# Probability tiles transposed four behind the scores instead of three, six buffers for them, and the product with v in one batch per group

## The edit

LAG goes from 3 to 4: the transposes of a tile, the copies out of `turn` and what follows come one tile later behind the scores. RING, the number of buffers for probabilities, negated maxima, row sums and inverses, goes from 4 to 6. Both parts of a group's product with v are issued one behind the other, in the turns with s % 6 equal to 4, and ScalarE's copy of the result (`copy_pv`) moves by a turn. The choice of clusters has its first two parts in one turn and ends a turn earlier. The transposed output weights no longer have a tile of their own but lie in `w2_in`, and the first load of w2 waits until they have been used.

```diff
-LAG = 3
+LAG = 4
 CONST_DVE = 10
-RING = 4
+RING = 6
...
-CHOOSE_AT = [3, 4, 5, 6, 7]
+CHOOSE_AT = [3, 3, 4, 5, 6]
 ONEHOT_AT = 8
...
-        w_outT_sb = sb("w_outT_sb", [P, CT, DM])
...
+        w_outT_sb = w2_in[:, 0:CT, :]
...
+            sp.wait_ge(out_gates_ready, 1)
             load_w2(0)
...
-                if s >= TILES and s % 6 == 0:
-                    copy_pv(s // 6 - 2)
+                if s >= 11 and s % 6 == 5:
+                    copy_pv((s - 11) // 6)
                 if s >= LAG:
                     copy_probT(s - LAG)
...
-            for s in range(NTILE + 6):
+            for s in range(NTILE + 7):
...
-                if s >= 9 and s % 6 in (3, 5):
-                    times_v(s // 6 - 1, (s % 6 - 3) // 2)
+                if s >= 10 and s % 6 == 4:
+                    for part in range(2):
+                        times_v((s - 10) // 6, part)
...
             def invert(k):
                 m = 2 * k % RING
                 eng.wait_ge(exp_done, 2 * k + 2)
-                if k >= 2:
-                    eng.wait_ge(prob_ready, 2 * k - 2)
+                if k >= RING // 2:
+                    eng.wait_ge(prob_ready, 2 * k - RING + 2)
...
-                if n + 1 < STEPS and i in CHOOSE_AT:
-                    choose(n + 1, CHOOSE_AT.index(i))
+                for part in range(5):
+                    if n + 1 < STEPS and i == CHOOSE_AT[part]:
+                        choose(n + 1, part)
```

## What the kernel has to compute

```python
q_assign = np.argmax(np.einsum('bhsd,hcd->bhsc', q_n, c_n), axis=-1)
k_assign = np.argmax(np.einsum('bhsd,hcd->bhsc', k_n, c_n), axis=-1)
mask = q_assign[:, :, :, None] == k_assign[:, :, None, :]
scores = scale * np.matmul(q, k.transpose(0, 1, 3, 2))
scores = np.where(mask, scores, -1000000000.0)
scores = scores - np.max(scores, axis=-1, keepdims=True)
attn = np.exp(scores)
attn = attn / (np.sum(attn, axis=-1, keepdims=True) + 1e-09)
return np.matmul(attn, v).astype(np.float32)
```

## Where the time went without the edit

| | us |
|---|---|
| time, median of 3 runs | 627.94 (627.52 to 630.17) |
| the profiled execution's own time | 628.02 |
| its span | 626.3 |
| TensorE matmuls busy | 544.8 (87%) |
| TensorE weight loads busy | 408.7 (65%) |
| VectorE busy | 349.3 (56%) |
| ScalarE busy | 287.0 (46%) |
| GpSimd busy | 202.5 (32%) |
| granted TensorE clock, mean | 0.980 |

### One profiled run, no edit

One profiled execution on the slowest core, in us unless ns is written; L12 is line 12 of the kernel. 1 busy time (PEld: TensorE's weight loads), 2 busy tenths in 40 slices (PEclk: granted clock), 3 DMA queues, 4 the chain that ended last, 5 costly groups with the idle time before them and its releaser, 6 DMA issues.

```text
span 626.3 us, 9662 instructions
## 1 busy us (share of the span) xinstructions
PE 544.8 (87%) x3264; PEld 408.7 (65%) x3265; DVE 349.3 (56%) x591; ACT 287.0 (46%) x488; POOL 202.5 (32%) x209
## 2 busy tenths in 40 slices
PE   2779888797989797888999999199999999999995
PEld 1666556555555565555555444199999999989994
DVE  3185656666666756555699260044464754565641
ACT  3376656666666666655432411033343533344330
POOL 6476656665666565433000016001000010000010
PEclk9989999999999999999999999589999999999998
DMA  8404040302204010530491009601638245738451
GB/s 296 151 2 128 25 127 25 93 36 54 99 27 126 27 25 27 165 131 2 143 310 35 2 7 309 188 18 34 232 111 272 68 170 172 250 112 269 166 165 45
DMA packets 32121, 72.65 MB, mean 116 GB/s; under 512 B 4531, under 2 KB 6615, under 8 KB 32088
## 3 DMA queue, kind: packets, MB, share of 16 engines
q1 hardware_dynamic: 27256, 61.19, 30.6%
q0 software_dynamic: 2240, 6.31, 2.6%
q10 hardware_dynamic: 2592, 4.74, 2.3%
HBM read 57.23 MB, written 12.88 MB: 112 GB/s over the span
## 4 chain that ended last, share of the span: by engine, by line
PE 74%; POOL 9%; issue 8%; DMA 4%; DVE 3%; ACT 1%; SPq 1%; POOLq 0%; ACTq 0%
PE s L873 19%; PE pvm L755 11%; POOL prob L472 7%; PE s L792 7%; PE turn L740 7%; PE s L805 6%; PE turn L886 5%; PE turn L890 5%; PE turn L885 5%; PE s L731 4%; PE s L732 3%; POOL kB L441 2%; DMA gate_w<-in_gates 2%; PE pvm L863 1%; DMA scattered<-y_row,slot_i 1%
## 5 line engine op out<-in xcount | busy, mean ns | idle before, releaser
L960 DVE TENSOR_REDUCE neg_max<-s 128x1 f32<-128x768 f32 x96 | 91.4, 953 | 88.5 <-PE s L732 87.4
L472 POOL TENSOR_SCALAR prob<-prob,inverse 128x768 f32<-128x768 f32 x96 | 86.1, 908 | 114.0 <-DVE inverse L970 114.0
L873 PEld LDWEIGHTS s<-rowsT,w_sb 128*128 128x128 f32 x1024 | 119.2, 195 | 2.7 <-DVE rowsT L1099 1.4
L873 PE MATMUL s<-rowsT,w_sb 128*128 128x128 f32 x1024 | 119.5, 279 | 1.0 <-DVE rowsT L1099 1.0
L740 PE MATMUL turn<-ident,prob 128*128 128x128 f32 x576 | 82.0, 279 | 35.5 <-POOL prob L472 34.8
L740 PEld LDWEIGHTS turn<-ident,prob 128*128 128x128 f32 x576 | 65.7, 142 | 52.7 <-POOL prob L472 49.3
L568 ACT ACTIVATE prob<-s,neg_max 128x768 f32<-128x768 f32 x96 | 86.4, 900 | 21.0 <-DVE neg_max L960 21.0
L509 POOL DMA_INDIRECT out<-rows_out,tags x16 | 15.8, 985 | 213.3 <-DVE rows_out L1125 213.3
L658 ACT ACTIVATE hidden_hi<-s 128x512 fp32r<-128x512 f32 x32 | 19.1, 598 | 129.0 <-PE s L873 129.0
L731 PE MATMUL s<-kA,qA 128*128 128x384 f32 x192 | 75.5, 393 | 1.9 <-DMA kB<-hotT 1.9
L562 ACT ACTIVATE probT<-turn 128x384 f32<-128x384 f32 x96 | 47.1, 491 | 63.7 <-PE turn L740 63.0
(11 more groups left out here) (137 smaller groups left out, 634.4 us busy)
## 6 DMA issues: line engine op xcount, KB each, us to landing
w_in<-in_w SPq DMA_DIRECT2D x32, 512.0 KB, 4.9
w_sb<-in_w SPq DMA_DIRECT2D x32, 512.0 KB, 3.4
qk<-in_qkT SPq DMA_DIRECT2D x8, 768.0 KB, 4.5
kk<-in_kkT SPq DMA_DIRECT2D x8, 768.0 KB, 6.0
scattered<-blank SPq DMA_DIRECT2D x21, 257.0 KB, 7.2
rows_in<-scattered ACTq DMA_DIRECT2D x18, 257.0 KB, 3.7
v_tok<-in_v SPq DMA_DIRECT2D x8, 384.0 KB, 3.3
qB<-hotT SPq DMA_DIRECT2D x16, 96.0 KB, 2.1
```

The costliest lines, as they stand in the source:

```text
L472: pool.tensor_scalar(prob[m][:, :], prob[m][:, :], inverse[:, m:m + 1], 1.0, ALU.mult, ALU.mult).then_inc(prob_ready, 1)
L873: mm = pe.matmul(banks[f // 4][:, (f % 4) * P:(f % 4 + 1) * P], w1_sb[r][:, c, f * P:(f + 1) * P], rowsT[:, c, :], start=(c == 0), stop=(c ...
L960: eng.tensor_reduce(neg_max[:, m:m + 1], s_ring[j % 2][:, :, 0:HALF], AX.XY, ALU.max, negate=True).then_inc(max_ready, 1)
```

## Measured

Faster: a run takes 6.2% less time than it did.

The changed kernel took 589.1 us (588.23 to 589.56) beside 627.73 us of the kernel before in the same rounds: ratio 0.938, 95% interval 0.935 to 0.941, a saving of 38.6 us. The forecast was 609 us with a range of 599 to 622.

The account below looks back on a forecast made before the run. TensorE paces attention, stopped mostly by waits for GpSimd's probabilities. Groups of six tiles go from 17 to about 15.7 us: 16 x 1.3 = 21 us saved, less 2 us at the ends, giving 609 us, range 599 to 622.

Parts of the forecast that it names:

- Where the wait was: Attention: TensorE's transposes at L740 wait 30.6 us in 35 places for GpSimd's probabilities; one more tile of lag removes it.
- what comes back: Attention: the single transpose buffer and two score buffers give back about 1.2 us a group in new waits.
- a ceiling of 40 us: Attention: the most to be saved, waits of 30.6 + 5.2 us, with the first and last tiles up to 40 us.
- TensorE's work: Attention: work stays the same, with TensorE busy 14.5 us per group of six tiles, of which v is 4.3.
- The prediction's own terms: Attention, per group: about 10.2 us outside the batch with v; VectorE needs 10.8 and ScalarE 11.0 us of work.
- The ends: Start and end of attention: 2 us taken off the 21 us saved over 16 groups.
- The onehot: Attention: TensorE's transposes wait 5.2 us for the onehot; choosing a tile earlier should remove most of it.
- The strongest way to the other side: Attention: the batch starves VectorE and ScalarE throughout; tiles between take 2.15 us, a group 17.2 us, the kernel 632 us.

## Afterwards

### Why the prediction was wrong

**Main cause.** The time fell from 627.7 to 589.1 us because TensorE no longer waits for probabilities whose inverse VectorE had put behind the row maximum of newer scores. Between 64 and 264 us these waits went from 24.8 us in 29 places to none listed, those for the onehot from 5.2 us to none, and TensorE's busy share there from 84% to 96%. The direct evidence is the kernel before with only that order swapped (inverse first, row maximum second): 591.5 us, 35 of the 38.6 us, with no longer lag, no more buffers, no batch and no earlier choice. The onehot's wait went with the swap too.

How long the inverse was held up shows in the kernel before. VectorE was through with its copy at 185.25 us, and the exp of the pair had ended at 185.73. But next in VectorE's order stood a row maximum whose scores came only at 187.68, so the inverse began at 188.56, 2.8 us after that exp's end:

```profile
184.69 0.56 DVE L977 COPY probT<-turn 128x384 f32<-128x384 f32 x1 [0.64 <-PE turn L740]
...
185.53 0.20 ACT L568 ACTIVATION_READ_ACCUMULATOR prob<-s,neg_max 128x1 f32 x1
...
188.56 0.16 DVE L968 TENSOR_SCALAR inverse<-row_sum 128x2 f32<-128x2 f32 x1
```

**Where the wait was: right.** The prediction read the held-up inverse from the timeline and said that a tile more of lag makes the wait vanish. It vanished. What it did not say is that the lag is one of three cures. A product with v placed in an even turn, between that row maximum and the transposes that need the inverse, covers the wait too: the kernel before with both parts one turn later took 602.5 us. With the lag alone put back to 3 the changed kernel took 600.4 us, so four behind instead of three is worth 11 us on top of the rest. These shares overlap and do not add: swap, shift and lag all remove the same wait.

**The batch as such: little.** Put into one batch in an odd turn, with all else as before, the product with v changed nothing in the time (628.2 us, ratio 1.001, 0.999 to 1.003), though steps at the full clock took 33.5 instead of 34.1 us. Split into two parts in even turns, the changed kernel took 595.0 us, 5.9 us more than with one batch. Once a step TensorE then waits up to 1.5 us at the first scores, most likely for the transfer of the onehots, which the whole batch otherwise covers.

**The step that failed: what comes back.** The sum had a ceiling of 40 us, which was about right (attention gave 38.2 us). It then took half of it away: VectorE and ScalarE were said to cover only part of the batch, having one tile's work queued, so that new waits of 1.2 us a group would leave a group at 15.7 us. Measured were 14.59 us. Two terms were off. TensorE idles 0.55 us a group, not 1.2: of the 1.1 us in a step of two groups 0.7 are for copies out of the single transpose buffer, 0.4 for the next step's logits, and none is listed for the score buffers. And TensorE's work did not stay the same: it was 14.0 us a group and not 14.5. Together they are the 1.1 us between 15.7 and 14.59, or 18 us in 16 groups. Why the work fell is open. One batch in place of two parts does not explain it: TensorE's busy time is 13.9 us a group in the changed kernel with v in two parts, and 14.1 us in the kernel before with the swap, also two parts.

**Why the engines kept up.** The prediction's own terms did not give its 1.2 us. VectorE had 10.8 us of work a group and ScalarE 11.0, and 10.2 us remained between batches; one tile's work under the batch, a sixth, takes off 1.8 us and leaves 9.0 and 9.2 us, which fit. The trace bears that out. During the batches at 134.49 and 148.96 us of the changed kernel VectorE worked for 2.0 and 2.9 us, the second with part of the choice behind its tile, and was then idle for 3.02 and 2.08 us before the next row maximum; ScalarE worked for 2.1 us in each. Of VectorE's 11.3 us a group and ScalarE's 10.8 (22.65 and 21.53 us in a step) 8.9 and 8.7 us are left for the 14.59 - 4.09 = 10.5 us between batches. So idle time of these two in the batch does not come back as a wait of TensorE.

**The ends.** The prediction took 2 us off for them, about right: 16 groups of 17.06 - 14.59 us would be 39.5 us, and attention gave 38.2. The first result came 5.4 us earlier (copied at 51.1 and not 56.5 us), since the waits stood in the first group too and its product now ends a turn earlier. But the last two copies lie 11.6 us apart, and 8.0 before.

**The onehot: right in size, incomplete in cause.** The earlier choice was said to remove most of 5.2 us, and none of it is listed any more. With the late choice put back the changed kernel took 596.2 us, 7 us more, so this small line of the change is a real part of its gain. But with the order swap the onehot wait vanished with the late choice in place, and with v one turn later it fell to 0.2 us. VectorE's onehot instruction took 1.66 us before, 1.02 after, 1.92 with the late choice put back and 0.55 with the swap (medians). Its length goes with what GpSimd does beside it, as the last section shows, so where it stands matters.

**The strongest way to the other side** was a stage that runs at the pace of VectorE and ScalarE with handovers, 2.15 us a tile between batches, for 632 us (its 17.2 us a group make 631). Between batches a tile took (14.59 - 4.09)/6 = 1.75 us.

### What to carry to other kernels

When an engine waits for a short instruction of another, look at what stands ahead of it in that engine's own order: two instructions of 0.17 us stood behind one of 0.95 us and behind the wait for its input, and cost TensorE 4.1 us in five of the twelve tiles of a 34.1 us step. Swapping them did without buffers or lag nearly what the larger change did. Where work must be placed somewhere on the pacing engine, put it between the release of a slow path and its use; the same work a turn earlier or later was worth 24 us. And before charging a stage with starved engines, take the work that they do in the gap off their total, and compare the rest with the time outside it: idle time of an engine that still fits costs nothing.

### What the runs showed of the hardware

VectorE's onehot instruction (bfloat16, two inputs in SBUF) has the same shape in all kernels but took 0.55, 1.02, 1.66 or 1.92 us, depending on what GpSimd was doing. Another of the same kind, `pick`, took 0.35 us with the late choice and 0.90 us in the changed kernel, where GpSimd's scaling ran beside it. Late choice, lag 4, with GpSimd in the elementwise subtraction of k from 71.44 to 73.25 us:

```profile
71.44 1.81 POOL L442 TENSOR_TENSOR kB<-kk,kA 64x768 fp32r<-64x768 f32 x1
...
71.76 1.91 DVE L955 TENSOR_TENSOR onehot<-cluster_no,first 128x384 bf16<-128x384 bf16 x1
```

It ends at 73.67, 0.42 us behind GpSimd's end. In the swapped kernel GpSimd's same instruction had ended at 73.07 us when the onehot began:

```profile
71.23 1.84 POOL L441 TENSOR_TENSOR kB<-kk,kA 64x768 fp32r<-64x768 f32 x1
...
73.18 0.55 DVE L953 TENSOR_TENSOR onehot<-cluster_no,first 128x384 bf16<-128x384 bf16 x1
```

An inverse over two elements a partition took 0.15 to 0.17 us before. After the change three of the six in a step took 0.32, 0.47 and 1.12 us, all beside a subtraction of GpSimd, as here that of q (ends 106.63 us, the inverse 106.66):

```profile
104.82 1.81 POOL L451 TENSOR_TENSOR qA<-qk,qA 64x768 fp32r<-64x768 f32 x1
...
105.54 1.12 DVE L970 TENSOR_SCALAR inverse<-row_sum 128x2 f32<-128x2 f32 x1
```

The Trainium skill, in "SBUF — State Buffer", section "Who interferes with whom", says that VectorE and GpSimd share one pair of ports, an exclusive lock which whoever issues first has for its whole instruction, and counts a VectorE tensor_tensor with both inputs in SBUF and tensor_scalar in its faster modes among those that contend. By that rule, the trace agrees: VectorE's instruction ends right behind GpSimd's (0.42 us for the onehot, 0.03 us for the inverse), and is not merely slower. Which conditions put the inverse into the faster mode no run here tried. A turn's difference in where VectorE's small instructions stand made 0.55 or 1.92 us of the same work, and 1.02 instead of 1.92 us was probably part of what the earlier choice won; that share was not isolated.
